# Delta-rule attention ahead of two expert layers: products of the write on four parts of the array, fold row moved, square root first

### What is the reference?

```
def _attn_ref(q, k, v, beta):                 # q, k, v: (4, 8, 768, 48)
    k_n = k / (np.linalg.norm(k, axis=-1, keepdims=True) + 1e-06)
    for t in range(S):
        kt, vt, bt = (k_n[:, :, t], v[:, :, t], beta[:, :, t, None])
        y[:, :, t] = np.einsum('bhd,bhde->bhe', q[:, :, t], state)
        v_old = np.einsum('bhde,bhd->bhe', state, kt)
        state = state + bt[:, :, :, None] * np.einsum('bhd,bhe->bhde', kt, vt - v_old)
    return y

def _moe_ref(x, w_gate, w1, w2):              # x: (3072, 384), 8 experts, width 1024
    logits = x @ w_gate
    P = np.exp(logits - logits.max())
    for _ in range(8):
        P /= P.sum(1, keepdims=True) + 1e-09
        P /= P.sum(0, keepdims=True) + 1e-09
        P *= N / E
    for e in range(E):
        out += P[:, e:e + 1] * (np.maximum(x @ w1[e], 0.0) @ w2[e])
    return out

def _moe2_ref(x, w1, w2, w3, w_out):
    return (((x @ w1) * (x @ w2)) @ w3) @ w_out

def reference(...):
    x = _attn_ref(q, k, v, beta)  ->  tokens by features
    return _moe2_ref(x=_moe_ref(x=x, ...), ...)
```

### What does the change do?

Four things change. The keys of quad 1 are loaded with the two heads of a pair exchanged by partitions, so that in quad 1 the products of `write` go from one half of the rows to the other half of the columns, and `read_delta` back again; quad 0 stays as it was. `write` takes the two quads in turn inside each pair and waits for both residuals ahead of the first. The eight products of the fold's last row block move from bodies 0 to 3 into body 4, two in place 4 and six in place 15, with half of w_out loaded anew over the key rows; the load of the first expert's w1, which lies over the same rows, waits for them. VectorE transposes the Gram's diagonal blocks of the next body, and ScalarE takes their square roots, first in each body. The warm-up has five matmuls and not three.

```diff
@@ -130,6 +131,7 @@
         v3_sb = nc.alloc_sbuf_tensor_at("v3_sb", [128, F], F32, offset=place[1] + tile4)
         v3_turned = nc.alloc_sbuf_tensor_at("v3_turned", [128, 3, F // 2], F32, offset=place[1] + tile4 + 4 * F)
         v3o_sb = nc.alloc_sbuf_tensor_at("v3o_sb", [128, DM], F32, offset=place[1] + tile4 + 10 * F)
+        v_out_late = k_rows[0][:].rearrange("q c j b d -> q (c j b d)")[:, 0:FC // 2 * DM].rearrange("q (m n) -> q m n", n=DM)
         w_raw = nc.alloc_sbuf_tensor_at("w_raw", [128, 2, FC * DM], F32, offset=place[2] + 8 * FC * DM)
         w1_raw = w_raw[:, 0].rearrange("q (k m) -> q k m", k=K)
         diagonal = l_prob[:].rearrange("q i j -> q (i j)")[:, 0:BLK * BLK:BLK + 1]
@@ -155,7 +157,7 @@
         gate_loaded, gate_zero, gate_ready = sem("gate_loaded"), sem("gate_zero"), sem("gate_ready")
         turned_x, x_high, x_low, w_high, w_low = sem("turned_x"), sem("x_high"), sem("x_low"), sem("w_high"), sem("w_low")
         upd_done, state_ready = sem("upd_done"), sem("state_ready")
-        vo_loaded = sem("vo_loaded")
+        vo_loaded, vo_late = sem("vo_loaded"), sem("vo_late")
         v3_loaded = sem("v3_loaded")
         v3_turn_done, v3_turned_ready, v3o_done, v3o_ready = (
             sem("v3_turn_done"), sem("v3_turned_ready"), sem("v3o_done"), sem("v3o_ready"))
@@ -163,7 +165,7 @@
         w1_loaded, w2_loaded = sem("w1_loaded"), sem("w2_loaded")
         block = ctx.enter_context(nc.Block())
 
-        NORM, WARM = 9, 3
+        NORM, WARM = 9, 5
         INV = 2 * BLK
         TURNS = GROUP * QUADS
         STATE = HALF + D
@@ -185,7 +187,7 @@
         first_steps += steps("kt", 1, TURN) + steps("kw", 1, WIDE) + steps("qw", 0, WIDE)
         ORDER, BANK, PREVIOUS, latest = [], [], [], {}
         for order, ring in [(first_steps, (4, 5, 2, 3))] + [
-                (body_steps(g), (4, 5) if g < FOLD_BODIES else (4, 5, 6, 7)) for g in range(GROUPS)
+                (body_steps(g), (4, 5) if g < FOLD_BODIES else (4, 5, 6) if g == FOLD_BODIES else (4, 5, 6, 7)) for g in range(GROUPS)
         ] + [(steps("logits", GROUPS - 1, 1) + steps("back", GROUPS - 1, 1), (4, 5, 6, 7))]:
             for step in order:
                 at = len(ORDER)
@@ -211,13 +213,19 @@
             return k_loaded[g % AHEAD], 128 * (g // AHEAD) + 128
 
         FOLDS, FOLDS_FIRST, PLACES_FIRST, PLACES = 2 * FC + FC * FC, 12, 1, 16
+        LAST_ROW = {4: 2, 15: FC - 2}
 
         def folds(g, place):
             if g < 0:
                 first, end = (FOLDS_FIRST * i // PLACES_FIRST for i in (place, place + 1))
+            elif g < FOLD_BODIES:
+                places, at = FOLD_BODIES * PLACES, PLACES * g + place
+                first, end = (FOLDS_FIRST + (FOLDS - FC - FOLDS_FIRST) * i // places for i in (at, at + 1))
+            elif g == FOLD_BODIES:
+                first = FOLDS - FC + sum(n for p, n in LAST_ROW.items() if p < place)
+                end = first + LAST_ROW.get(place, 0)
             else:
-                places, at = FOLD_BODIES * PLACES, PLACES * g + place
-                first, end = (FOLDS_FIRST + (FOLDS - FOLDS_FIRST) * min(i, places) // places for i in (at, at + 1))
+                return range(0)
             return range(first, end)
 
         def fold(u):
@@ -232,6 +240,8 @@
         Where = namedtuple("Where", "update0 subtract1 mask split values update1")
         WHERE = [Where(10, 13, 14, 16, 18, 22) if g < FOLD_BODIES else Where(8, 11, 12, 14, 16, 19) for g in range(GROUPS)]
 
+        EARLY_ROOT = range(GROUPS)
+
         def loop(body):
             for g in range(GROUPS):
                 body(g, g % 2, g < GROUPS - 1, g < GROUPS - 2)
@@ -250,18 +260,26 @@
                             sp.dma_start(dst[head, c, :, b, 0:D], src[h, g, c][:, b * QP:(b + 1) * QP]).then_inc(loaded, 16)
 
             def load_k(g):
-                load_rows(k_in, g, k_rows[g % AHEAD], k_loaded[g % AHEAD])
+                for c in range(GROUP):
+                    for h in range(2):
+                        for b in range(QUADS):
+                            sp.dma_start(k_rows[g % AHEAD][HEADS[h ^ b], c, :, b, 0:D], k_in[h, g, c][:, b * QP:(b + 1) * QP]
+                                         ).then_inc(k_loaded[g % AHEAD], 16)
 
             def body(g, par, nxt, nxt2):
                 if nxt2 and g > 0:
                     sp.wait_ge(upd_done, TURNS * g)
                     load_k(g + 2)
+                if g == FOLD_BODIES:
+                    sp.wait_ge(upd_done, TURNS * g)
+                    sp.dma_start(v_out_late, v_out[0:FC // 2 * 128].rearrange("(m p) n -> p m n", p=128)).then_inc(vo_late, 16)
                 if nxt:
                     if g > 0:
                         sp.wait_ge(resid_ready, TURNS * g)
                     load(v_in, g + 1, v_raw[1 - par], v_loaded[1 - par])
                 if nxt and not nxt2:
                     sp.wait_ge(made, after("t", g, COMPOSE - 1))
+                    sp.wait_ge(v3o_done, FC)
                     for k, rows, src in feature_rows(w1[0]):
                         sp.dma_start(w1_raw[rows, k], src).then_inc(w1_loaded, 16)
                 if not nxt:
@@ -321,7 +339,7 @@
                 kind, i, m = fold(u)
                 if kind == "turn":
                     act.wait_ge(v3_turn_done, 2 * i + m + 1)
-                    act.copy(v3_turned[:, (2 * i + m) % 3], v3_bank[:]).then_inc(v3_turned_ready, 1)
+                    act.copy(v3_turned[:, (2 * i + m + 2) % 3], v3_bank[:]).then_inc(v3_turned_ready, 1)
                     if m and i + 1 < FC:
                         act.dma_start(v3_sb[:], v3_in[i + 1]).then_inc(v3_loaded, 16)
                 elif m == FC - 1:
@@ -339,6 +357,8 @@
             def take_x(g, c):
                 part = slice(c * B * CHUNK, (c + 1) * B * CHUNK)
                 if g == FOLD_BODIES and c == 0:
+                    act.wait_ge(v3o_done, FC - 1)
+                if g == FOLD_BODIES + 1 and c == 0:
                     act.wait_ge(v3o_done, FC)
                     act.wait_ge(v3o_stored, 16 * FC)
                 act.wait_ge(turned_x, 2 * (GROUP * g + c) + 1)
@@ -394,6 +414,8 @@
                     ins.then_inc(y_ready, 1)
 
             def body(g, par, nxt, nxt2):
+                if nxt and g in EARLY_ROOT:
+                    lengths(g + 1)
                 act.wait_ge(inv_ready, 2 * g + 1)
                 for x in range(2):
                     act.activation(t_turned[:, :, x * BLK:(x + 1) * BLK], d_turned[:], ACT.Copy, scale=in_block[:, x:x + 1]
@@ -404,7 +426,7 @@
                              ).then_inc(inverse_zero, 1)
                 composed(g, 0)
                 composed(g, 1)
-                if nxt:
+                if nxt and g not in EARLY_ROOT:
                     lengths(g + 1)
                 take(g, 0)
                 composed(g, 2)
@@ -596,12 +618,15 @@
                         update(1, 0)
                         update(1, 1)
 
+                if nxt and g in EARLY_ROOT:
+                    take_blocks(g + 1, 1 - par)
                 subtract(0, 0)
                 subtract(0, 1)
                 if g > 0:
                     split_x(g - 1, 1)
                 if nxt:
-                    take_blocks(g + 1, 1 - par)
+                    if g not in EARLY_ROOT:
+                        take_blocks(g + 1, 1 - par)
                     mask(g, 0)
                     norms(g + 1, 1 - par)
                     invert(g + 1, between)
@@ -647,12 +672,16 @@
             def turned(c, j, h):
                 return c * PAIRS + 2 * j + h
 
+            def turned_key(b, c, j, h):
+                return turned(c, j, h ^ b)
+
             def bank(kind, g, i=0):
                 at = AT[kind, g, i]
                 if PREVIOUS[at] is not None:
                     pe.wait_ge(copied, PREVIOUS[at] + 1)
-                elif BANK[at] >= 6:
+                elif BANK[at] == 6:
                     pe.wait_ge(v3_turned_ready, 2 * FC)
+                elif BANK[at] == 7:
                     pe.wait_ge(v3o_ready, FC)
                 return bank_of(kind, g, i)
 
@@ -673,7 +702,7 @@
                     for x in range(2):
                         for b in range(QUADS):
                             for h in range(2):
-                                both = k_turned[par][feats(b), turned(c, i, h)].rearrange("q (x t) -> q x t", x=2)
+                                both = k_turned[par][feats(b), turned_key(b, c, i, h)].rearrange("q (x t) -> q x t", x=2)
                                 first = h * HALF + x * BLK
                                 mm = pe.matmul(out[b][first:first + BLK, i * CHUNK:(i + 1) * CHUNK], both[:, x],
                                                both[:, ::-1] if x else both, start=True, stop=True)
@@ -686,9 +715,9 @@
                 for i in range(QP):
                     for b in range(QUADS):
                         for h in range(2):
-                            slot = turned(c, i, h)
```

(34 more changed lines are left out.)

### What does the profiler show before the change?

How to read it: one execution, slowest core, us unless ns; L and a number is a source line. 1 busy time by engine, 2 the same in 40 slices (tenths; PEclk the granted TensorE clock), 3 DMA queues, 4 the chain that set the end, 5 groups by cost and what they waited for, 6 DMA issues and landing times.

```text
span 2225.2 us, 41705 instructions
## 1 busy us (share of the span) xinstructions
PE 2165.6 (97%) x16682; PEld 1801.4 (81%) x16682; DVE 673.2 (30%) x1240; ACT 513.7 (23%) x945; POOL 392.0 (18%) x346
## 2 busy tenths in 40 slices
PE   6989979999999999999999999999999999999998
PEld 5767777888888888888888888888888888888887
DVE  6777754322122222222212222221222222311111
ACT  4444432112111211211121121112112111322221
POOL 0000002002011311401121131113113111522221
PEclk8898879999999999999999999999999999999999
DMA  7333210001000100100020011002001001000001
GB/s 163 60 72 72 43 55 29 21 9 56 15 9 9 61 9 9 52 19 9 6 64 9 9 40 30 9 5 66 9 9 52 19 9 33 29 15 14 14 15 28
DMA packets 118745, 70.23 MB, mean 32 GB/s; under 512 B 81408, under 2 KB 111104, under 8 KB 118656
## 3 DMA queue, kind: packets, MB, share of 16 engines
q1 hardware_dynamic: 115600, 63.57, 11.0%
q10 hardware_dynamic: 3056, 5.34, 0.7%
HBM read 62.50 MB, written 6.39 MB: 31 GB/s over the span
## 4 chain that ended last, share of the span: by engine, by line
PE 84%; DVE 0%; issue 0%; ACT 0%; DVEq 0%; ACTq 0%
PE mbank L1249 35%; PE mbank L1263 35%; PE mbank L1411 9%; PE mbank L1426 5%; DVE x_lo L1227 0%; DVE h_lo L1132 0%; DVE stage L1389 0%; ACT x_lo L1120 0%; ACT weights L1080 0%; DVE scaled L1149 0%; DVE sums L1184 0%; DVEq L1148 0%; ACT h_hi L1075 0%; ACTq L1074 0%
## 5 line engine op out<-in xcount | busy, mean ns | idle before, releaser
L1249 PE MATMUL mbank<-x_hi,weights 128*128 x2304 | 710.8, 390 | 2.1 <-DVEq L1185 1.4
L1263 PE MATMUL mbank<-h_hi,weights 128*128 128x512 f32 x2304 | 709.3, 389 | 0.0
L1132 DVE SCALAR_TENSOR_TENSOR h_lo<-mbank,h_hi 128x512 fp32r<-128x512 f32 x384 | 265.6, 692 | 954.8 <-ACT h_hi L1075 954.4
L1075 ACT ACTIVATE h_hi<-mbank 128x512 fp32r<-128x512 f32 x384 | 229.7, 598 | 1247.6 <-PE mbank L1249 1247.6
L1249 PEld LDWEIGHTS mbank<-x_hi,weights 128*128 128x128 f32 x2304 | 433.1, 188 | 92.6 <-issue 1.5
L1263 PEld LDWEIGHTS mbank<-h_hi,weights 128*128 128x128 f32 x2304 | 432.3, 188 | 89.9
L1249 PE MATMUL mbank<-x_lo,weights 128*128 x1152 | 448.7, 390 | 0.0
L1263 PE MATMUL mbank<-h_lo,weights 128*128 128x512 f32 x1152 | 448.1, 389 | 0.0
L1039 POOL TENSOR_TENSOR acc<-acc,scaled 128x512 f32 (+1 forms) x126 | 159.3, 1293 | 1009.2 <-DVE scaled L1149 1009.2
L1249 PEld LDWEIGHTS mbank<-x_lo,weights 128*128 128x128 f32 x1152 | 216.5, 188 | 45.0
L1263 PEld LDWEIGHTS mbank<-h_lo,weights 128*128 128x128 f32 x1152 | 216.4, 188 | 44.9
(11 more groups left out here) (129 smaller groups left out, 1235.8 us busy)
## 6 DMA issues: line engine op xcount, KB each, us to landing
stage<-in_moe_w_dram SPq DMA_DIRECT2D x64, 192.0 KB, 3.5
p_wide<-p_rows SPq DMA_DIRECT2D x48, 256.0 KB, 3.2
stage<-in_moe_w_dram SPq DMA_DIRECT2D x168, 64.0 KB
k_rows<-in_k_dram SPq DMA_DIRECT2D x48, 96.0 KB, 3.1
q_rows<-in_q_dram SPq DMA_DIRECT2D x48, 96.0 KB, 3.1
v_raw<-in_v_dram SPq DMA_DIRECT2D x24, 192.0 KB, 4.6
out_dram<-stage SPq DMA_DIRECT2D x48, 96.0 KB, 2.1
v_sb<-in_moe_w_dram ACTq DMA_DIRECT2D x7, 512.0 KB, 5.1
```

Source lines behind the costliest of these rows:

```text
L1075: act.activation(h_hi[:, f % RING], banks[f % 2][:], ACT.Relu).then_inc(high_h, 1)
L1132: dve.scalar_tensor_tensor(h_lo[:, f % RING], banks[f % 2][:], 0.0, h_hi[:, f % RING].bitcast(F32), ALU.max, ALU.subtract).then_inc(low_h, 1)
L1249: mm = pe.matmul(banks[f % 2][:], w[:, k, f], x[:, tile], start=first, stop=(k == K - 1 and x is x_lo))
L1263: mm = pe.matmul(banks[2 + K * s + k][:], w[:, f, cols], h[:, f % RING], start=(f == 0 and w is w2_hi and h is h_hi), stop=(f == FC - 1 an ...
```

### What were the times without the change?

| what | us |
|---|---|
| time before, median of 3 runs | 2228.39 (2222.49 to 2228.44) |
| the profiled execution: its own time, its span | 2226.89, 2225.2 |
| body 0 / 1 / 2 / 3 | 52.0 / 52.0 / 50.6 / 53.9 |
| TensorE busy in body 0 / 1 / 2 / 3 | 47.97 / 46.81 / 48.20 / 48.90 |
| body 4 (264.5 to 313.0), TensorE busy in it | 48.5, 38.00 |
| 313.0 to 350.0 (body 5), TensorE busy in it | 37.0, 30.53 |
| VectorE busy in body 2 | 38.59 |
| two products of the fold, one after the other | 0.91 |
| `bank L765 <- issue`, waits of TensorE up to 340 us | 6.3 in 6 waits |
| `bank L678 <- issue`, the same | 10.8 in 7 waits |
| the granted clock in body 2 / 3 / 4 | 0.93 / 0.94 / 0.72 |

### Faster or slower?

The edit hardly moved the run time (-0.27%).

The changed kernel takes 2220.66 us (median of 20 runs, 2211.91 to 2226.67) against 2226.97 us for the kernel before on the same chips (2222.14 to 2230.53). The ratio is 0.9973, 95% interval 0.9965 to 0.9982: faster by 6 us, not by the 17 that were forecast. The profiled execution took 2220.51 us, its span 2218.8.

What follows compares the result with a forecast made beforehand. The prediction took TensorE to bound bodies 0 to 3. There 16.8 us less about 4 us at "issue" gives 12.8 us; 4 us from bodies 4 and 5 make 17 us: 2211.5 us, range 2202 to 2219.

Steps and rivals of the forecast that it cites:

- bodies 4 and 5 together win 4 us: Bodies 4 and 5: body 4 shrinks by some 4 us, body 5's earlier start gains nothing; some 4 us remain.
- The 18 us of the load: Load of w1: some 18 us from issue, so issued about 42 us into body 4 it lands at about 60.
- 16.8 us less work: Bodies 0 to 3: 4.2 us less per body from shorter products, serial copies and fewer fold products; 16.8 us in four.
- 4 us given back: Bodies 0 to 3: about 4 us more idle time at "issue", since short products follow each other more densely.
- The main step: Write and read of delta: 64 products fall to about 1.15 us, 0.92 us less in each of four calls per body.
- The 0.9 us priced for the two fold products: Bodies 0 to 3: two fold products leave each body, saving 0.9 us per body.
- the inverse does not become the bound: VectorE's chain gets the square root about 5 us sooner, so it stays behind TensorE and doesn't become the bound.
- priced at 3.5 us: Body 4: the moved fold products take 3.5 us and fit into the 5.97 us of waiting for the inverse.
- about 4 forecast: Body 4: the body shrinks by some 4 us.

### Why was the prediction wrong?

The forecast was 17 us faster, 2211.5 us with 2202 to 2219; the kernel became 6 us faster and takes 2220.66 us. The direction was right. The size missed in the last two of the six bodies; in the first four other misses cancelled. Bodies are counted from 0, so body 5 is the last.

**The main cause of the outcome.** The exchange of the heads makes the kernel 15 us faster by itself (ratio 0.9932), and the load of the first expert's w1, pushed back to the end of body 4, takes most of the gain away. With the whole change but w1 loaded at its old time, the kernel took 2204.21 us, ratio 0.9918; with w1 late the ratio is 0.9973. The difference is 12 us. In the profiled executions most of it lies in body 5, which took 37.5 us before, 49.4 after and 34.1 with w1 early. Of these last 15.3 us, 6.6 are the longer wait of TensorE ahead of `grow` and 8.6 the work behind it, done at a lower clock. The kernel with w1 early also had all moved fold products at the end of body 4; up to the end of the first write of body 5 both kernels took 15.0 us, so that is not where they differ.

**The step that failed: bodies 4 and 5 together win 4 us.** The forecast saw the mechanism: the load waits for the last fold product, is issued about 42 us into body 4, lands at about 60, and ScalarE wants it sooner. It was issued at 40.6 us and had landed at 63.2 us; ScalarE was ready at 53.4 us. Two terms were wrong.
- The 18 us of the load were taken from a stretch in which it ran alone. Issued late, it had the load of w2 on the same queue 4.2 us behind its own first issue, and took 22.6 us. It also took 22.3 us with the square root put back, and 21.3 us where only this load was made late in the kernel before, both with the load of w2 behind it. So it landed 3.2 us later than forecast. ScalarE lost 9.8 us and TensorE 7.6 us to the wait.
- The forecast had no term for TensorE's clock. Its own numbers leave about 22 us from the landing of w1 to the first product of the experts; the changed kernel took 29.3 us, 7.4 more, at a granted clock of 0.50 in all of body 5. The same stretch took 25.2 us before (clock of body 5 0.77) and 22.1 us with w1 early (0.90).

Together these 10.6 us turn the forecast 4 us of gain into a loss of 6.6 us (5.4 us won in body 4, 12.0 lost in body 5).

How much of the low clock is due to the late load is not shown. In the changed kernel TensorE was at the low clock from the start of body 5, after 2.60 us of idle time, and had not left it when the stall came 15 us later; before, it began low too and was back at full speed after 14 us. So there the stall can only have kept the clock down. In the kernel with the square root put back behind the composition it did bring it down: ahead of the stall the write's matmuls ran at a granted clock of 1.00, in the stall it fell to 0.50, and behind 8.3 us of waiting `grow` took 1.53 us, not the 0.94 of full speed. The page "TensorE: Matmul & The Clock Gate" of the Trainium skill, section "HAM oscillation — how this bites in real kernels", tells of products that start cold again behind waits for a transfer, and the 0.94 and 1.53 us of `grow` agree. But with the exchange alone, where nothing stalled, the clock also fell to 0.50 for the last 12 us of body 5. From `grow` to the first product of the experts it took 26.8 and 26.0 us in the two kernels that had stalled for 7.6 and 8.3 us, and 18.2 to 21.8 us in the four that had not. That speaks for the stall, on one execution of each.

**Bodies 0 to 3: the sum was right, in part by luck.** Forecast were 16.8 us less work and 4 us given back, 12.8 us in all; TensorE's busy time fell by 17.1 us and the bodies by 12.1 us. The main step held: sixty-four matmuls of the write or of the read of delta (32 fp32 products, two matmuls each) fell from 2.07 to 1.15 us, as foreseen from the residual's 1.15 us. Two misses worked against each other. The 0.9 us priced for the two fold products that leave each body are the time of one; two take 1.46 to 1.56 us, some 2.4 us more in four bodies. And the granted clock of bodies 1 to 3 was 0.90 each after the change and 0.97, 0.93 and 0.94 before, for which the forecast had no term either. The 4 us were charged to "issue", where nothing came: 15.4 us before, 15.9 after. Instead there are waits for ScalarE's and VectorE's results, 5.1 us where there had been 0.3, 2.3 of them for the copies of the first composition, which now stand behind the square root. On the four quarters the page "TensorEngine Tiling (Array Packing)" of the Trainium skill, section "64×64 Mode (4 tiles)", lists four independent tiles, two halves of rows by two of columns; before, these products used two of them, and the trace agrees with 32 ns and 18 ns a matmul.

**The square root first: right that the inverse does not become the bound, but it would not have done so without it either.** VectorE's wait for the root fell from 5.10 to 1.99 us in body 3. With the root put back behind the composition the kernel took 2217.4 us, ratio 0.9972, and none of bodies 1 to 5 began with a wait for the inverse that was more than 0.3 us longer. So this part of the change is worth nothing that can be measured while w1 comes late; with w1 early it was not tried.

**Body 4: the gain was right, the price of the fold too low.** The eight moved fold products were priced at 3.5 us; the six at the end of the body alone took 4.1 us. They fitted into the wait for the inverse all the same, which shrank from 5.97 to 2.60 us, and the body by 5.4 us, about 4 forecast. The shortening comes with the exchange and not with the fold: with the exchange alone body 4 took 42.5 us and the wait stayed at 6.12.

**Left out of the forecast: the warm-up.** With two more warm-up products the first sixteen transposes of keys took 1.94 us and not 3.53, and body 0 began 1.7 us earlier. The three kernels with the longer warm-up entered body 0 at 50.6 to 50.9 us, the three with the short one at 52.2 to 52.7. No run changed this alone.

What stays open: whether the moved fold row and the longer warm-up are worth the 3 us by which the change with w1 early beats the exchange alone (0.9918 and 0.9932; their intervals overlap), and what sets the clock in body 5.

### What carries over to other kernels?

When a change puts a transfer's source or target memory to another use, price the transfer at its new place: who shares its queue there, how long it takes from first issue to first use, and which copies stand behind it in the order of the engine that waits. A faster chain ahead of a fixed transfer makes the wait longer: the same late load cost 3.6 us (0.2 to 6.9) in the kernel before, which reached it late, and about 12 us in the changed one. Small products that follow each other with short waits are also priced by the clock they run at: the same last body took 34.1 us at a granted clock of 0.90 and 49.4 at 0.50, of which 6.6 were waiting. And products of 64 rows by 64 columns should walk through all four quarters of the array before they come back to the first, which can be had by exchanging halves of the data already at the load.

### What did the runs show of the hardware?

The loads of w1 and w2 move the same 1.5 MB and, each alone, differ fourfold in rate. The changed kernel from 286 to 326 us, in slices of 1 us (tenths of the DMA engines' time, GB/s):

```profile
DMA  0000004322379999998222232222221000000000
GB/s 0 0 0 16 0 0 92 105 78 100 118 169 249 200 202 206 243 230 177 105 106 107 102 123 102 106 102 97 98 103 69 9 16 0 0 0 0 16 0 0
```

and the kernel before in the same window, with the end of w1 alone at the left and w2 alone at the right:

```profile
DMA  2232200000000000000000000000899990000000
GB/s 98 102 127 98 94 20 0 0 0 16 0 0 0 25 8 0 0 0 16 0 0 16 0 0 0 0 0 0 114 339 404 401 328 2 2 0 16 0 0 0
```

Alone, w1 moves at about 100 GB/s with 2 to 3 tenths of the engines busy, w2 at about 400 GB/s with 9 tenths. Together they reach 200 to 249 GB/s, and after that the rate is back at 100. The six transfers of w1 each take four groups of 16 rows from memory into 64 partitions; that of w2 goes over 128 rows on one side and 128 partitions on the other. The page "DMA: Bandwidth & Descriptors" of the Trainium skill, section "Why a DMA increments its semaphore by 16 and not by 1", states that the number of engines is the largest up to 16 that divides the slowest dimension of both sides. By that rule w1, with four groups on one side and 64 partitions on the other, would use four of 16; the trace agrees with its 2 to 3 tenths. No run loaded w1 with another pattern.
